# Two routed expert layers behind attention: the first tile of layer 1 runs both projections before the next expert's weight splits

## What was changed

- TensorE: `transpose_h(0, 0)` and `down(0, 0, 0, 0)` come ahead of the wait for the tables; `step1(1)` no longer holds tile 0's second half.
- ScalarE: the `sel` copy comes ahead of the weight splits and all eight first splits ahead of tile 0's rows. `h_hi(0, 0)` follows tile 0's relus at once; only then come the table wait and the next expert's splits, `w1` before and `w2` after tile 1's step.
- VectorE: seven of the eight first splits come ahead of tile 1's rows and one behind them; then `h_lo(0, 0)` and the gate scaling of tile 0. The next expert's splits go around `x_lo(0, 2)`. All eight router products of tile 0 move into step 2 (`late=0`), where three stood.
- The eleven small constant instructions of VectorE move from between the last two batch elements of attention to the last element's `route_shift`.

```diff
@@ attention_steps
             with eng.Fori(0, B - 1) as b:
                 element(b, lambda f, m, *args: f(b, *args))
-            if between:
-                between()
             element(B - 1, lambda f, m, *args: f(B - 1, *args) if m < UNITS else None)
@@ tensor
             up(0, 0, 0, 0, 0)
             up(0, 0, 0, 0, 1)
             transpose_x(0, 1)
+            transpose_h(0, 0)
+            down(0, 0, 0, 0)
             pe.wait_ge(table_ready, 1)
-            step1(1)
+            step1(1, prev=False)
             step1(2)
@@ scalar
+            act.wait_ge(select_ready, 1)
+            nc.scalar.activation(sel[:, :, 1, :], sel[:, :, 0, :], ACT.Copy, scale=iota_p[:, 0:1]).then_inc(select_ready, 1)
             for stored in x_stored:
                 act.wait_ge(stored, 16 * (B + 1))
-            for u in range(W1U):
-                split_hi(0, u, 0, 0)
-            act.wait_ge(select_ready, 1)
-            nc.scalar.activation(sel[:, :, 1, :], sel[:, :, 0, :], ACT.Copy, scale=iota_p[:, 0:1]).then_inc(select_ready, 1)
-            for u in range(W1U, W1U + 2):
+            for u in range(W1U + W2U):
                 split_hi(0, u, 0, 0)
             x_hi(0, 0)
-            for u in range(W1U + 2, W1U + W2U):
-                split_hi(0, u, 0, 0)
-            act.wait_ge(table_ready, 1)
-
-            def split_next(i):
+
+            def split_next(i, units=range(W1U + W2U)):
...
             step(0, 0, prev=False)
-            split_next(0)
-            step(0, 1)
+            h_hi(0, 0)
+            act.wait_ge(table_ready, 1)
+            split_next(0, range(W1U))
+            step(0, 1, prev=False)
+            split_next(0, range(W1U, W1U + W2U))
             split_next(1)
             step(0, 2)
@@ vector
             def route_shift(b):
                 chain.start(pre + per * b)
+                if isinstance(b, int):
+                    constants()
...
-            attention_steps(dve, unit, {UNITS + LEAD - 2: route_shift, UNITS + LEAD - 1: route}, constants)
+            attention_steps(dve, unit, {UNITS + LEAD - 2: route_shift, UNITS + LEAD - 1: route})
...
-            def step(st, i, cur=True, nxt=True, prev=True, prev2=True):
+            def step(st, i, cur=True, nxt=True, prev=True, prev2=True, late=SOON):
                 if prev:
                     h_lo(st, i - 1)
                 if prev2:
-                    second_logits(i - 2, range(SOON, E))
+                    second_logits(i - 2, range(late, E))
...
             build_tables()
-            for u in range(W1U, W1U + 2):
+            for u in range(W1U, W1U + W2U - 1):
                 split_lo(0, u, 0, 0)
...
-            step(0, 0, prev=False, prev2=False)
-            for u in range(W1U + 2, W1U + W2U):
-                split_lo(0, u, 0, 0)
-            split_next(0)
+            def next_gates(i):
+                dve.wait_ge(xlo_done[0], val(i + 2))
+                chain(vec.tensor_copy(gates[:, 0:1], gates[:, 1:2]))
+                chain(vec.tensor_copy(gates[:, 1:2], gates[:, 2:3]))
+
+            x_lo(0, 1)
+            split_lo(0, W1U + W2U - 1, 0, 0)
+            next_gates(0)
+            h_lo(0, 0)
             dve.wait_ge(gate_loaded, 16)
-            step(0, 1, prev2=False)
+            dve.wait_ge(down_done[0], 1)
+            ts(y[:, 0:DM], bank[5][:, :], gates[:, 0:1], None, ALU.mult).then_inc(y_done[0], 1)
+            split_next(0, range(W1U))
+            x_lo(0, 2)
+            dve.wait_ge(y_done[0], 1)
+            next_gates(1)
+            split_next(0, range(W1U, W1U + W2U))
             split_next(1)
-            step(0, 2)
+            step(0, 2, late=0)
             split_next(2)
```

More of the change, by code:

```diff
@@ L409, in first_expert, with attention_steps @@
                                           ALU.is_equal))
-        def attention_steps(eng, unit, route=None, between=None):
+        def attention_steps(eng, unit, route=None):
             for n in range(LEAD):
@@ L1167, in split_next @@
                     np_ = act.snap(1 - par, min_val=0, max_val=1)
-                    for u in range(W1U + W2U):
+                    for u in units:
                         split_hi(0, u, g + 1, np_)
             step(0, 0, prev=False)
-            split_next(0)
-            step(0, 1)
+            h_hi(0, 0)
[3 more added lines that the diff above has]
+            split_next(0, range(W1U, W1U + W2U))
             split_next(1)
@@ L1344, in unit, with constants @@
                     token_biases()
+            def constants():
+                dve.wait_ge(const_ready, 3)
+                vec.memset(one_row[:, :], 1.0).then_inc(route_consts, 1)
+                vec.tensor_scalar(negpad[:, :], pad_row[:, :], -1.0, None, ALU.mult).then_inc(route_consts, 1)
+                vec.tensor_scalar(tile_row[:, :], iota_t[:, :], float(P), None, ALU.mult).then_inc(route_consts, 1)
+                for t in range(STEPS):
+                    vec.tensor_scalar(digits[:, t, :], digits[:, t, :], 28 - 4 * t, None, ALU.logical_shift_left).then_inc(route_consts, 1)
             def route_shift(b):
                 chain.start(pre + per * b)
+                if isinstance(b, int):
+                    constants()
                 dve.wait_ge(logits_out, PU * (b + 1))
@@ L1536, in split_next @@
                     np_ = dve.snap(1 - par, min_val=0, max_val=1)
-                    for u in range(W1U + W2U):
+                    for u in units:
                         split_lo(0, u, g + 1, np_)
-            step(0, 0, prev=False, prev2=False)
-            for u in range(W1U + 2, W1U + W2U):
-                split_lo(0, u, 0, 0)
-            split_next(0)
-            dve.wait_ge(gate_loaded, 16)
-            step(0, 1, prev2=False)
+            def next_gates(i):
[6 more added lines that the diff above has]
+            h_lo(0, 0)
+            dve.wait_ge(gate_loaded, 16)
+            dve.wait_ge(down_done[0], 1)
[5 more added lines that the diff above has]
+            split_next(0, range(W1U, W1U + W2U))
             split_next(1)
-            step(0, 2)
+            step(0, 2, late=0)
             split_next(2)
```

## The computation

```python
def _moe_ref(x, modality_id, w_gate, modality_bias, w1, w2):
    logits = x @ w_gate + modality_bias[modality_id]
    e_idx = np.argmax(logits, axis=1)
    ...
    for e in range(E):
        mask = e_idx == e
        h = np.maximum(x[mask] @ w1[e], 0.0)
        out[mask] = gate_w[mask, None] * (h @ w2[e])
    return out

def _moe2_ref(x, w_gate, w1, w2):
    logits = x @ w_gate
    ...
        h = np.maximum(x[mask] @ w1[e], 0.0)
        out[mask] = h @ w2[e]
```

## Where the time went without the edit

| | us |
|---|---|
| time, median of 3 | 1024.88 |
| lowest, highest | 1023.1, 1025.88 |
| the profiled execution's own time | 1022.8 |
| its span in the profile | 1021.1 |
| TensorE matmul busy | 889.8 (87%) |
| VectorE busy | 668.8 (66%) |
| ScalarE busy | 307.7 (30%) |
| mean granted TensorE clock | 0.933 of full |

### One profiled run, no edit

The page is one execution under the profiler, slowest core; times in us unless marked ns, Lnnn a source line. Parts: engine busy times, 40 slices in busy tenths (PEclk is TensorE's granted clock), DMA queues, the critical chain, the costliest instruction groups (busy, mean ns, idle before and its releaser), DMA issues.

```text
span 1021.1 us, 21157 instructions
## 1 busy us (share of the span) xinstructions
PE 889.8 (87%) x7011; PEld 726.3 (71%) x7012; DVE 668.8 (66%) x1938; ACT 307.7 (30%) x630; POOL 287.8 (28%) x390
## 2 busy tenths in 40 slices
PE   4899999974599999999999832799999999998998
PEld 3787778763488888888888621677786868686887
DVE  5767466648566666666666668687877778784450
ACT  2554445434422222222222101223232323234331
POOL 5843324201001111111111104051506060606321
PEclk9999999975699999999999955699999999999999
DMA  9795859381501111111111004142424242336110
GB/s 190 117 180 110 163 106 169 92 258 31 177 22 42 41 41 41 41 41 45 45 44 41 15 22 166 34 181 61 179 77 158 93 154 101 128 124 218 62 63 31
DMA packets 46141, 99.76 MB, mean 98 GB/s; under 512 B 7264, under 2 KB 19600, under 8 KB 45952
## 3 DMA queue, kind: packets, MB, share of 16 engines
q1 hardware_dynamic: 27344, 61.64, 21.4%
q0 software_dynamic: 8048, 26.30, 8.6%
q10 hardware_dynamic: 10688, 11.01, 5.3%
HBM read 79.33 MB, written 19.61 MB: 97 GB/s over the span
## 4 chain that ended last, share of the span: by engine, by line
PE 63%; DVE 21%; issue 5%; POOL 4%; DMA 4%; ACT 3%; DVEq 0%; ACTq 0%; POOLq 0%
PE bank L826 27%; PE bank L984 9%; PE bank L970 6%; PE bank L734 3%; PE bank L931 3%; POOL slot_hot L680 3%; PE bank L715 3%; DVE w_low L1752 2%; DMA q_eye<-in_q 2%; PE bank L775 2%; PE bank L854 2%; DVE hl L1742 2%; PE bank L752 2%; PE bank L724 2%; DVE xl L1756 2%
## 5 line engine op out<-in xcount | busy, mean ns | idle before, releaser
L680 POOL TENSOR_SCALAR slot_hot<-iota_l,mlo 128x128 bf16<-128x128 f32 x96 | 77.6, 824 | 194.0 <-DVE mlo L1724 194.0
L1495 DVE SCALAR_TENSOR_TENSOR bank<-y,wg 128x512 f32<-128x512 f32 x192 | 126.7, 722 | 4.9 <-ACT y L1188 2.2
L970 PE MATMUL bank<-xh,w_high 128*128 128x384 f32 x256 | 91.3, 357 | 8.6 <-DVE xl L1756 7.2
L626 POOL DMA_INDIRECT y_rows<-y,sidx x24 | 24.0, 1001 | 230.7 <-DVE bank L1495 230.7
L826 PE MATMUL bank<-w_high,xh 128*128 (+1 forms) x200 | 83.4, 417 | 6.0 <-DVE gates L1477 3.3
L826 PE MATMUL bank<-w_high,hh 128*128 x192 | 79.2, 412 | 10.8 <-DVE hl L1484 10.8
L970 PE MATMUL bank<-xh,w_low 128*128 128x384 f32 x256 | 86.7, 338 | 0.0
L970 PE MATMUL bank<-xl,w_high 128*128 128x384 f32 x256 | 86.6, 338 | 0.0
L1108 ACT ACTIVATE hh<-bank 128x512 fp32r<-128x512 f32 x48 | 26.1, 596 | 199.9 <-PE bank L854 199.9
L984 PE MATMUL bank<-w_high,hh 128*128 128x512 f32 x192 | 83.7, 436 | 0.0
L826 PE MATMUL bank<-w_low,xh 128*128 (+1 forms) x200 | 80.9, 404 | 0.0
(11 more groups left out here) (313 smaller groups left out, 1908.1 us busy)
## 6 DMA issues: line engine op xcount, KB each, us to landing
w_landed<-in_moe_w SPq DMA_DIRECT2D x16, 2048.0 KB, 10.5
va<-in_v_win SPq DMA_DIRECT2D x16, 585.0 KB, 7.0
raw_w<-in_moe_w SPq DMA_DIRECT2D x4, 2048.0 KB, 11.7
k_raw<-in_k SPq DMA_DIRECT2D x16, 384.0 KB, 10.2
q_eye<-in_q ACTq DMA_DIRECT2D x16, 384.0 KB, 7.6
x_rows<-x ACTq DMA_DIRECT2D x12, 384.0 KB, 12.0
wg<-in_moe_w_gate SPq DMA_DIRECT2D x1, 2048.0 KB, 26.9
x_rows<-x SPq DMA_DIRECT2D x4, 387.0 KB, 8.4
```

The source lines that it names most:

```text
L626: pool.indirect_dma_start(out=dst[:, :], out_offset=bass.IndirectOffsetOnAxis(ap=sidx[:, 0:1], axis=0), in_=(y if rows is None else rows)[ ...
L680: last = g.tensor_scalar(slot_hot[:, j, :], iota_l[:, :], mlo[:, j:j + 1], None, ALU.is_equal)
L970: last = mm(bank[HIDDEN[n % 3]][:, 0:CAP], w[:, q % 2, c, f], a[:, c, :], start=c == 0 and t == 0, stop=c == KC - 1 and t == 2)
L1495: stt(bank[6 + e % 2][:, :], y[:, 0:DM], 1.0, wg2[:, e, :], ALU.mult, ALU.mult, accum_out=y[:, DM + e:DM + e + 1]).then_inc(l2_out, 1)
```

## On the chip

The kernel now needs 0.53% less time.

| | kernel before | changed kernel |
|---|---|---|
| median, us (20 executions each, same chip) | 1023.9 | 1018.91 |
| ratio, 95% interval | | 0.9947 [0.9926, 0.9968] |
| second comparison, us (23 and 12 executions) | 1019.25 | 1017.17 |
| ratio, 95% interval | | 0.9971 [0.9946, 0.9995] |
| third comparison, us (29 and 12 executions) | 1019.17 | 1016.57 |

The change makes the kernel 0.3 to 0.5% faster in these three comparisons; the first, with which the prediction is to be held, gives 5.0 us between medians, the others 2.1 and 2.6. The comparisons ran on more than one chip, so their ratios are compared and not their times.

The account below looks back on a forecast made before the run. TensorE was taken to wait on ScalarE and VectorE, then to be full. Tile 3 starting 8 us earlier, less about 1 us for the late store, plus 0.3 for constants, gave 7.3 us: 1017.5 us, range 1014.5 to 1021.0.

Parts of the forecast that it names:

- The main cause: After tile 1's up-projection: TensorE idles 10.81 us for tile 0's low hidden rows, behind second-expert splits and a 9.36 us load.
- a term of 2.7 us: After the idle stretch: 36 matmuls take 11.05 us where they take 8.40 us at full clock.
- The step from the stretch to the end: After the stretch TensorE is full, each tile 12.9 us or less, so the saving should reach the kernel's end.
- The start of down-projection 0: Tile 0 in layer 1: VectorE's preceding work ends near 260.2 us, then down-projection 0 runs until near 268.
- Tile 2's up-projection: After tile 1's up-projection and the transposes, to 274 us, tile 2's rows hold TensorE about 1.5 us.
- tile 3 starts 8 us earlier: Layer 1, tile 3: starts near 289 us instead of 297, the main gain of 8 us.
- about 1 us: Before down-projection 2: eight router products at 0.65 us in one piece, with the row store behind them, delay it that much.
- the sum: Whole kernel: the predicted gains and losses together save 7.3 us.
- The constants: Middle of attention: moving the constant instructions out is worth 0.3 us.
- The way to the other side: Next tiles: VectorE's splits and eight products, 10 us, hold TensorE repeatedly at half clock; kernel ends at 1026 us; slower 0.04.

## Looking back

### Why the prediction was right, and which terms were off

It forecast 1017.5 us, 7.4 us less than the 1024.88 us of the first times, and faster by over 0.3%. Measured were 1018.91 against 1023.9 us, 5.0 us less (0.9947 [0.9926, 0.9968]), and in two more comparisons 2.1 and 2.6 us less (0.9971 and 0.9968). The direction and the range held; the gain was put too high, and it was in part luck that the first comparison gave the largest of the three.

- **The main cause is the one that was forecast.** TensorE no longer waits 10.8 us (12.2 in a second trace of the old program) for the low part of tile 0's hidden rows behind the second expert's weight splits and the 9.4 us load (10.8 in the second trace) ahead of them. With these rows alone put back behind the splits, the wait was 18.7 us, layer 1 took 12.6 us more than in the changed kernel, and the whole kernel 1029.85 us in the one execution taken. From the row indices (the last result of the sorting) to the start of layer 2 the kernel before took 347.1 and 349.9 us and the changed kernel 343.3, 343.4 and 343.9: a gain of about 5 us (348.5 minus 343.5), where the whole kernel gained 5.0, 2.1 and 2.6 us.
- **What the gain is made of.** In the first pair of traces down-projection 2 started 3.9 us earlier after the row indices. Only 2.3 us of that is less idle time on TensorE, because 10.1 us of shorter waits took the place of the 10.8 and of another 1.8 us. The other 1.6 us is the higher granted clock (0.88 against 0.78) in which the same 188 matmuls ran, where the forecast had a term of 2.7 us for the matmuls at half clock behind the long wait.
- **The step from the stretch to the end** ("what is saved here should reach the end") is not shown by the traces. From down-projection 2 to layer 2 both kernels take 282.5 us in the first pair of traces, but in layer 2 the changed kernel's traces lose what layer 1 gained (see below). That the kernel is faster as a whole is known from the timed executions, 12 to 29 of each kernel in each comparison.
- **The start of down-projection 0** was placed 21.0 us after the row indices and came at 20.7. Tile 2's up-projection was placed at 36.3 and came at 36.6, with a wait of 2.46 us, not 1.5.
- **The step that was mis-sized: "tile 3 starts 8 us earlier", then "about 1 us" for tile 0's store.** Tile 3's up-projection started 6.5 us earlier (51.2 against 57.7 us after the indices), because down-projection 1 waited 1.53 us for hidden parts that VectorE could make only after its splits of `w2`, the second expert's second matrix, a wait that the sum did not hold. And down-projection 2 waited 2.45 us, not 1. Here the mechanism was the forecast one: eight products in one piece (5.2 us), then the row store (2.8 us), then the next write of `y`, five products, and only then tile 2's hidden parts. With five of the products moved ahead of the `w2` splits, the write of `y` no longer waited for the store and the wait before down-projection 2 was gone, but that trace had a low clock and TensorE was late by itself, so this shows the link only in part. Down-projection 2 so started 3.9 us earlier in the first pair of traces, where the sum had 7.0 and 0.3 for the constants.
- **The constants** were put at 0.3 us. Moved alone they gave 1.0003 [0.9975, 1.0031]: nothing measurable, and an interval too wide to test 0.3 us.
- **Not foreseen: layer 2.** Its code is the same, but it took 440.3 to 440.6 us in three traces of the changed kernel against 434.8 and 432.8 in two of the kernel before. Of five like phases, three or four took 50.7 to 51.2 us with the granted clock at 0.97 in the changed kernel; in the kernel before none or one did, and the others took 49.5 us at 1.00. Added to layer 1, this leaves the changed kernel's traces 1.0 to 2.4 us longer from the indices to the end (783.7 to 784.3 us against 781.9 and 782.7). A delay of 0.57 us ahead of layer 2 brought the changed kernel's to one long phase and 437.3 us; that the place of the phases decides is suggested by this one trace and not shown. How much of it the timed executions have on average stays open: the same delay moved the ratio only from 0.9968 to 0.9960 (changed kernel) and to 1.0021 [0.9997, 1.0045] (kernel before).
- **Not the change's: attention's end.** It came 6.1 us sooner in the first trace after the change, but 8.3 us sooner in a second trace of the kernel before (230.96 against 239.21 us). In ten of the eleven traces the indices are ready between 229.3 and 233.7 us; the first trace of the kernel before is the odd one.
- **The way to the other side** (VectorE's piled-up work holding TensorE in the next tiles, each time with a spell at half clock) happened in its first half: three waits, 6.4 us together. The low clock followed none of the three in the changed kernel; the only low spell near them came before, during down-projection 0, behind a wait of 3.62 us. With five products early it did follow such waits: 16 us at 0.79 of full clock and layer 1 at 346.9 us.

One comparison stays unexplained. The changed kernel with the constants put back gave 0.9998 [0.9973, 1.0023] although its trace has the full gain in layer 1 (343.2 us); the changed kernel's own three ratios are 0.9947, 0.9971 and 0.9968. The intervals of the second and third overlap with it, that of the first does not. The kernel with five products early, timed on the same chip, gave 0.9988 [0.9967, 1.0010]. The changed kernel itself was not timed on that chip, so a chip where the change is worth nothing is not ruled out.

### What to carry to other kernels

When a bottleneck engine waits for a small product of two helper engines, look at what stands ahead of it in their queues: work for a later expert, with a load in it, must not stand ahead of work that the next matmul needs. Replay the helper's queue to the end of the backlog, with single-buffered tiles (here `y` and its store), because what is moved out of the way comes back there: here waits of 12.6 us became waits of 10.1 us, and a good part of the gain was that no low clock followed the later ones. Then follow the saving to the end of the kernel: a stage with unchanged code (here layer 2) can run at another granted clock. And where two traces of one program differ by more than the effect (here 8.3 us in attention), compare the stretch that the change touches between marks of its own, and the whole time only over many executions.

### What the runs showed of the hardware

- The end of attention in one and the same program differed by 8.3 us between two traces (239.21 and 230.96 us). In changed kernels it lay between 229.3 and 233.7 us. What made the first trace late is not shown: its granted clock from 100 to 190 us was 0.94 and that of the second 1.00, but the changed kernel's first trace had 0.94 there too and was ready at 233.07 us.
- TensorE's granted clock fell from 2.4 to 1.2 GHz for short spells inside phases of layer 2 that do the same work: one such spell made a phase of 49.5 us into one of 50.6 to 51.2 us. Once it had fallen in one phase, it mostly did so in the next too (three in a row in three traces of the changed order, four in a row in two, with a granted clock of 0.97 in each). In the one trace with 0.57 us of delay ahead of layer 2 only one of the five fell.
- The load of the second expert's weights took 9.36, 9.52, 10.76 and 11.16 us on the chain of waits in four traces with the old order of layer 1, and TensorE's wait behind it was 10.81, 10.97, 12.22 and 12.59 us: it follows the load to 0.1 us.
- The Trainium skill, page "TensorE: Matmul & The Clock Gate", section "Part 1: The HAM clock gate", says that the monitor's window runs free of the kernel's start, so that one kernel shows different counts of slow matmuls from run to run. The traces agree as far as they go: in the kernel before, none of the five like phases of layer 2 had a spell of slow matmuls in the first trace and one had in the second.
